# Router search of a mixture-of-experts kernel: five rounds of 63 levels become six rounds of 31

**Profiler page.** How to read it: one execution, slowest core, us unless ns; L and a number is a source line. 1 busy time by engine, 2 the same in 40 slices (tenths; PEclk the granted TensorE clock), 3 DMA queues, 4 the chain that set the end, 5 groups by cost and what they waited for, 6 DMA issues and landing times.

```text
span 1022.6 us, 22803 instructions
## 1 busy us (share of the span) xinstructions
PE 977.8 (96%) x9293; PEld 592.3 (58%) x9293; DVE 517.3 (51%) x1210; ACT 456.8 (45%) x1078; POOL 289.6 (28%) x282
## 2 busy tenths in 40 slices
PE   5879999999999999999999999997999999999996
PEld 4746655565565566556556655454555665655553
DVE  5665454554455455445544521366666667565200
ACT  4566566657656566666656545500111110211220
POOL 1055223433343243334324400002022222131311
PEclk9789999999999999999999999997999999999999
DMA  6661211211211211111120000004224134043400
GB/s 201 205 195 36 55 32 44 67 31 38 75 31 30 66 47 31 60 53 30 30 73 23 30 11 26 1 16 155 79 93 147 58 136 147 24 170 140 178 23 24
DMA packets 51336, 74.44 MB, mean 73 GB/s; under 512 B 27040, under 2 KB 45600, under 8 KB 48800
## 3 DMA queue, kind: packets, MB, share of 16 engines
q1 hardware_dynamic: 43504, 31.98, 10.9%
q0 software_dynamic: 5376, 34.61, 9.1%
q10 hardware_dynamic: 2352, 6.40, 2.0%
HBM read 58.80 MB, written 9.44 MB: 67 GB/s over the span
## 4 chain that ended last, share of the span: by engine, by line
PE 84%; DVE 6%; DMA 3%; POOL 2%; issue 2%; ACT 1%; SPq 1%; POOLq 0%; ACTq 0%; DVEq 0%
PE banks L1500 24%; PE banks L1515 23%; PE banks L1648 10%; PE banks L1658 5%; PE banks L1427 3%; PE banks L1547 3%; PE banks L1602 2%; DMA work<-x_rows,idx 2%; PE banks L1447 2%; DVE work L1181 2%; PE banks L1464 2%; POOL work L791 2%; PE banks L1422 2%; PE banks L1405 2%; PE banks L1671 2%
## 5 line engine op out<-in xcount | busy, mean ns | idle before, releaser
L1500 PE MATMUL banks<-xT,wi 128*128 128x384 f32 x768 | 274.1, 495 | 2.5 <-DVE g L1036 1.4
L1515 PE MATMUL banks<-wo,g 128*128 128x392 f32 x672 | 245.4, 501 | 0.0
L728 POOL TENSOR_TENSOR work<-work 128x384 f32<-128x384 f32 x112 | 130.6, 1185 | 244.1 <-ACT work L644 233.2
L1500 PEld LDWEIGHTS banks<-xT,wi 128*128 128x128 f32 x768 | 140.4, 190 | 96.2 <-DVE work L1036 5.9
L1515 PEld LDWEIGHTS banks<-wo,g 128*128 128x128 f32 x672 | 121.2, 190 | 74.0
L841 ACT ACTIVATE sp<-banks 128x384 f32<-128x384 f32 x128 | 62.8, 491 | 201.9 <-PE banks L1500 201.9
L1648 PE MATMUL banks<-work 128*128 128x384 f32 x384 | 142.7, 503 | 0.4 <-ACT work L943 0.2
L1036 DVE SCALAR_TENSOR_TENSOR g<-banks,sp 128x384 f32<-128x384 f32 x112 | 62.1, 555 | 144.8 <-ACT sp L845 144.8
L734 POOL TENSOR_TENSOR work<-work 128x384 f32<-128x384 f32 x84 | 85.6, 1033 | 127.6 <-ACT work L651 127.5
L1658 PE MATMUL banks<-work 128*128 128x384 f32 x336 | 119.4, 495 | 0.0
L950 ACT ACTIVATE work<-banks 128x384 f32<-128x384 f32 x64 | 31.4, 491 | 185.4 <-PE banks L1648 185.4
(11 more groups left out here) (178 smaller groups left out, 993.5 us busy)
## 6 DMA issues: line engine op xcount, KB each, us to landing
work<-in_f SPq DMA_DIRECT2D x64, 72.0 KB, 2.1
work<-in_k SPq DMA_DIRECT2D x64, 72.0 KB, 2.0
work<-in_q SPq DMA_DIRECT2D x64, 72.0 KB, 2.0
work<-in_v SPq DMA_DIRECT2D x32, 144.0 KB, 2.2
x_rows<-x2s SPq DMA_DIRECT2D x7, 576.0 KB, 3.3
xT<-work SPq DMA_DIRECT2D x94, 36.0 KB, 1.9
work<-in_w_outT ACTq DMA_DIRECT2D x3, 1024.0 KB, 6.6
wi<-in_w_in ACTq DMA_DIRECT2D x1, 1536.0 KB, 10.0
```

Of the source, the lines that this page charges most:

```text
L728: ops.tensor_tensor(dst[rows, z, :], src[rows, s, :], expo[rows, (7 * u + e) % EXPO, :], ALU.mult).then_inc(done, 1)
L1500: last = nc.tensor.matmul(h_ps[:, n % 2, 0:TOK], wi[:, kk, ft * P:(ft + 1) * P], xT[:, t % 2, kk, :], start=(kk == 0), stop=(kk == KT - 1))
L1515: last = nc.tensor.matmul(x2_ps[:, m, 0:OW], g[:, n % 4, m * P:(m + 1) * P], wo[:, ft, :], start=(ft == 0), stop=(ft == FT - 1))
```

**Old kernel.**

- median of 3 runs: 1026.24 us
- the profiled execution: 1024.45 us
- its span in the trace: 1022.6 us
- TensorE busy: 977.8 us (96%)
- VectorE busy: 517.3 us (51%)
- chain of work that ended last: TensorE 84%, VectorE 6%, DMA 3%
- comparison with the levels, line 1223: 28 times, 1794 ns each
- flags, line 1229: 273 ns each
- limit and sum of the flags, lines 1230 and 1231: 224 and 219 ns
- start of the next round, line 1221: 215 ns

**Task.**

```python
def _moe2_ref(x, w_gate, w1, w2):          # x 3072 x 384, E = 8, F = 1024
    N, D = x.shape
    E = w_gate.shape[1]
    cap = N // E
    logits = x @ w_gate
    order = np.argsort(-logits.flatten())
    assigned = -np.ones(N, dtype=np.int64)
    counts = np.zeros(E, dtype=np.int64)
    for idx in order:
        tok, e = (int(idx) // E, int(idx) % E)
        if assigned[tok] >= 0 or counts[e] >= cap:
            continue
        assigned[tok] = e
        counts[e] += 1
...
    for e in range(E):
        mask = assigned == e
        h = np.maximum(x[mask] @ w1[e], 0.0)
        out[mask] = h @ w2[e]
```

**Modification.** The search has six rounds of 31 levels in place of five rounds of 63; both end at the same finest step, since 32^6 = 64^5. The limited flags are summed in one instruction with an accumulating output, and the step is multiplied in afterwards. The places of the rounds among an expert's products change, and the steps for ties, positions and list each stand two products sooner.

```diff
-ROUNDS = 5
-TMAX = 63
+ROUNDS = 6
+TMAX = 31
...
-POINT_AT = (53, 54, 11, 12, 17, 18, 23, 24, 28, 29, 34, 38, 41, 48)
+POINT_AT = (53, 54, 11, 12, 15, 16, 19, 20, 23, 24, 27, 28, 33, 36, 39, 46)
...
-ROWS_BESIDE = [1, 4] * (ROUNDS - 1) + [1, 5, 3, 3]
+ROWS_BESIDE = [1, 3] * (ROUNDS - 1) + [1, 5, 3, 3]
...
-                    step /= TMAX + 1
+                    last_step, step = step, step / (TMAX + 1)
...
-                        chain(V.tensor_scalar(new, rise[:, :], floor, None, ALU.add))
+                        chain(V.tensor_scalar(new, rise[:, :], last_step, floor, ALU.mult, ALU.add))
...
-                    chain(V.tensor_scalar(junk[:, :], ring[:, 1, 0:TMAX], step, step, ALU.mult, ALU.min))
-                    chain(V.tensor_reduce(rise[:, :], junk[:, :], AX.X, ALU.add))
+                    chain(V.tensor_scalar(junk[:, :], ring[:, 1, 0:TMAX], 1.0, 0.0, ALU.min, ALU.add, accum_out=rise[:, :]))
...
-                chain(V.tensor_scalar(level, rise[:, :], floor, None, ALU.add))
+                chain(V.tensor_scalar(level, rise[:, :], step, floor, ALU.mult, ALU.add))
```

**Estimate beforehand.** TensorE was taken to bound the kernel where the change acts: 1.3 us of added work, less 2.4 us of gather waits and 0.4 us of waits for the sums, gave -1.5 us, or 1024.7 us, between 1021 and 1029 us.

**Outcome.** Change in run time: -0.9%.

The changed kernel takes 1016.93 us (median of 4 runs, 1016.33 to 1017.24), the kernel before beside it 1025.8 us; the ratio is 0.991, with a 95% interval of 0.989 to 0.993. That is 8.9 us faster, where 1.5 us (1026.24 to 1024.7 us) were forecast.

A forecast was written before the change was run, and what follows sets the result against it.

The forecast's parts named there:

- In the experts TensorE does not wait for VectorE: Expert stage: VectorE's search runs beside near-gapless TensorE products, so its shorter comparison and saved instruction are worth no time there.
- the 0.4 us of my sum: Search rounds: TensorE's wait of under 0.1 us for the sums ahead of the ties goes, 0.4 us in all.
- Waits for gathered rows: Ahead of expert transposes: waits of 0.4 us each, 2.4 us in all, should vanish with the list two products sooner.
- The wait of 1.2 us after the dense layer: Longest gather wait, after the dense layer, where the rows written last must first land: 1.2 us, stays.
- TensorE's added work: Sixth round in seven routes: extra flag product and type changes, 0.1 to 0.2 us a route, about 1.3 us.
- The way to a slower kernel: Counting products: 31 columns hold TensorE like 63, seven rounds add 6.6 us, less 2.8 us of waits; ends at 1030 us.
- An earlier end of the low clock: After the dense layer: the low clock could end earlier and give another microsecond.
- The margins ahead of ties and positions: Ties and positions lie one product closer together in places; margins near 0.1 us, so no new wait is likely.

**Why the prediction was wrong.**

**The main cause.** In a typical expert TensorE stopped at four places, and the change removed all four. Measured by when an instruction starts after the one ahead of it, the stops were 0.25 us ahead of the first counting product of a search, 0.24 us ahead of the fifth, 0.30 us ahead of the sums (all three for VectorE) and 0.52 us ahead of the next expert's transposes (for the gather); afterwards there were none. A typical expert takes 38.36 us in place of 39.66 us, and the stretch from the first product up of the first expert to the last one's first transpose 263.56 us in place of 270.98 us, which is 7.42 us of a span that shrank by 7.6 us. Over the six experts whose transposes follow a list, the stops for VectorE were 4.5 us and those for the gather 3.4 us. With the accumulating sum alone, which changes no work of TensorE, a typical expert already took 39.15 us, and the kernel 1021.06 us against 1024.97 us.

**"In the experts TensorE does not wait for VectorE": this step failed.** I took VectorE's shorter comparison (0.80 us less, 994 in place of 1794 ns) and its saved instruction as worth nothing there, since the profile listed no wait. But a float32 instruction is shown busy for 0.486 us while the next starts after 0.323 us, so each stop behind one is shown 0.163 us too short. The stop of 0.30 us ahead of the sums appeared as 0.14 us between two rows, without a releaser, and I had booked it as under 0.1 us; it measured 0.30 us in each of six experts, 1.8 us in place of the 0.4 us of my sum. The stops ahead of the first and the fifth counting product, 2.7 us in all, were not in my sum. That busy time held waits shows in the stretch as a whole: TensorE's busy time fell from 266.42 to 263.13 us with 150 instructions more and nearly the same work. The Trainium skill, "Perfetto Trace Analysis", section "Identifying the Most-Contended Engine", says that the busy share of matmuls is no good measure of headroom because they are pipelined; the trace agrees, with 96% before and after. The page has pipelined instructions look smaller; here one of 384 columns is shown longer than its pace, 0.486 against 0.323 us.

**Waits for gathered rows: mechanism right, size too small.** I counted 0.4 us each, as shown, and 2.4 us in all; from start to start they were 0.44 to 0.82 us, 3.4 us in all. My account, that the sooner list removes them, names only one of two causes. The second of three gather issues took 1.83 us in the kernel before because it ran into VectorE's comparison of 63 levels, and took 1.04 us with 31. With six rounds of 31 levels alone, and the list as late as before, the gap was already down to 0.03 to 0.10 us in four of six experts. Widening that comparison to 63 again brought the gap back with the late list (0.63 to 0.76 us in five experts; 1022.55 us), but in only one expert with the sooner one (0.59 us; 1018.27 us). In the sixth expert, where no comparison follows the list, and where rows land late, only the sooner list helped: with 31 levels and the accumulating sum it took 2.5 us from the six intervals, and 1016.93 us against 1019.40 us.

**The wait of 1.2 us after the dense layer was to stay: it grew.** The three waits at the first expert came to 2.6 us, since the write of the last rows took 4.07 us in place of 2.65 us to land. Why, no run shows. It took back part of the 1.1 us that the first route, beside the dense layer, had gained up to its sums; that gain was not in my sum either.

**TensorE's added work: too high.** I expected 0.63 us for 24 products of 31 columns and 1.3 us more over seven routes. They hold the stream for 0.61 us. A round also has its flag product of 0.03 us and two changes of data type of 0.08 us. Five rounds of 0.76 us make 4.75 us with these, six of 0.61 us make 4.80 us: the sixth round costs TensorE 0.05 us a route, some 0.3 us over seven. The 1.3 us counted the flag product and the changes of type, but put six times 0.63 us equal to five times 0.76 us; at 0.61 us the six are 0.14 us shorter, which nearly pays for them.

**The way to a slower kernel** (31 columns hold TensorE as long as 63) did not come: 0.61 against 0.76 us. An earlier end of the low clock did not come either: from 700 to 720 us the mean granted clock was 0.66 before and after.

**The margins ahead of ties and positions** held: no gap stands there afterwards. A gap of 0.21 us ahead of the list stayed in all kernels; each keeps seven products between positions and list.

What each part is worth can't be added up. By the interval of 39.66 us, the accumulating sum alone gives 0.51 us, the levels alone 1.15 us, and all together 1.30 us, since sum and levels both close the gaps ahead of the fifth counting product and of the sums. The levels do most of it: 4.1 of 6.5 us over the six intervals.

**What to carry to other kernels.**

On a pipelined engine, take waits from the starts of neighbouring instructions and their steady pace, not from the idle time shown: here that turned the 0.4 us an expert that the list of waits named into 1.3 us. Where short steps of another engine interrupt a saturated stream, look whether each one is ready when its turn comes; an engine that is half idle overall can stop the stream at every hand-over. When a transfer issued by GpSimd is late, look at what VectorE runs during the issue. And a typical iteration is not the whole: the sooner list was worth 0.11 us in one, and 2.5 us over six.

**What the runs showed of the hardware.**

- A gather issue on GpSimd took 0.95 us by itself, 1.04 us where it began 0.20 us before a 0.93 us comparison of VectorE ended, and 1.83 us where it began 1.0 us before the end of a 1.73 us one: each ended 0.82 to 0.84 us after the comparison. One that had begun 0.25 us ahead of such a comparison was not held: it took 1.04 us and ended 0.94 us before it.
- 24 small bf16 products with a weight load each hold TensorE for 0.61 us with 31 columns and 0.76 us with 63, and 24 in f16 with 3 columns for 0.61 us too: from 3 to 31 columns the width cost nothing.
- A float32 instruction of 384 columns is shown busy for 0.486 us and the next starts 0.323 us after it; behind bf16 or f16 products the first one takes 0.406 us.
- VectorE's accumulating instruction over 31 or 63 columns is shown as two, 0.19 or 0.22 us and a read of 0.08 us; from its start to the next instruction's 0.23 or 0.27 us pass. Limit and reduce as two instructions over 63 columns took 0.51 us.
